# Loading the second expert's weights one block later, with one register load and one wait less, in an attention and mixture-of-experts kernel

### What is the reference?

```python
def _moe_ref(x, w_gate, w_output_gate, w1, w2):      # x (3072, 384), 8 experts, F = 1024
    logits = x @ w_gate
    e_idx = np.argmax(logits, axis=1)
    ...                                               # gate_w: softmax weight of the choice
    eom = 1.0 / (1.0 + np.exp(-(x @ w_output_gate)))
    for e in range(E):
        mask = e_idx == e
        h = np.maximum(x[mask] @ w1[e], 0.0)
        ye = h @ w2[e]
        out[mask] = gate_w[mask, None] * eom[mask, e, None] * ye

def reference(...):
    attn_out = _attn_ref(q, k, v, beta)               # y[t] = q[t] @ state, then the state takes in k[t], v[t]
    x = attn_out.transpose(0, 2, 1, 3).reshape(B * S, H * D)
    x = _moe_ref(x, ...)
    return _moe2_ref(x, ...)                          # soft slots: phi, w1, w2
```

### What does the change do?

The first choice of experts waits for one of GpSimd's constants instead of four. The second expert's two weight loads go from the routing block, where they stood ahead of the zeroed tails, to the experts block, behind the last four tails. The column at which an expert's result is written is read into a register only by ScalarE, which alone uses it; TensorE and VectorE make two register loads per expert instead of three.

```diff
@@ choose (Router)
         if b == 0:
-            dve.wait_ge(self.consts, 4)
+            dve.wait_ge(self.consts, 1)
@@ routing, block.sync
-            for e in range(2):
-                load(sp, e, w1[e], w2[e])
+            load(sp, 0, w1[0], w2[0])
             sp.wait_ge(ends_ready, 1)
             zero_tail(sp, 0, zeros, first_end)
@@ experts
-        def windows(eng, body, after=None):
+        def windows(eng, body, after=None, columns=False):
 ...
-                    start = eng.value_load(info[0:1, bass.ds(e, 1)], min_val=0, max_val=NTOK)
+                    if columns:
+                        start = eng.value_load(info[0:1, bass.ds(e, 1)], min_val=0, max_val=NTOK)
                     count = eng.value_load(info[0:1, bass.ds(e + E, 1)], min_val=1, max_val=TILES)
                     first = eng.value_load(info[0:1, bass.ds(e + 2 * E, 1)], min_val=0, max_val=TILES + E)
                     with eng.Fori(0, count) as i:
-                        col = nc.s_assert_within(
-                            eng.snap(start + i * WIN), 0, NTOK,
-                            skip_runtime_bounds_check_because="an expert's windows start within the tokens")
+                        col = None
+                        if columns:
+                            col = nc.s_assert_within(
+                                eng.snap(start + i * WIN), 0, NTOK,
+                                skip_runtime_bounds_check_because="an expert's windows start within the tokens")
                         body(pair, half, first + i, col)
@@ experts, block.sync
             for e in range(E // 2, E):
                 zero_tail(sp, e, zeros, late_ends)
+            load(sp, 1, w1[1], w2[1])
             load(sp, 2, w1s[0], w2s[0])
@@ experts, block.scalar
-            windows(act, body, after)
+            windows(act, body, after, columns=True)
```

### What does the profiler show before the change?

The page is one execution under the profiler, slowest core; times in us unless marked ns, Lnnn a source line. Parts: engine busy times, 40 slices in busy tenths (PEclk is TensorE's granted clock), DMA queues, the critical chain, the costliest instruction groups (busy, mean ns, idle before and its releaser), DMA issues. The chain is left out here.

```text
span 752.7 us, 23979 instructions
## 1 busy us (share of the span) xinstructions
PE 621.0 (83%) x10360; PEld 546.4 (73%) x10361; DVE 219.2 (29%) x511; ACT 186.5 (25%) x500; POOL 204.8 (27%) x518
## 2 busy tenths in 40 slices
PE   3548887789868898961499999999999999988864
PEld 2437776677757787741399999999999999955322
DVE  4334444455425424545011111111111111126104
ACT  5533443343524323332000000000001000023002
POOL 3385444553444552355000000000000000013650
PEclk9999788787868958975599999999999999999978
DMA  6777777766776533139867423223241505043967
GB/s 145 125 115 123 105 136 118 125 105 104 116 131 98 90 52 63 44 119 401 297 94 222 151 85 118 105 97 133 69 157 46 182 20 188 27 173 135 376 204 251
DMA packets 231360, 102.42 MB, mean 136 GB/s; under 512 B 197880, under 2 KB 223336, under 8 KB 231272
## 3 DMA queue, kind: packets, MB, share of 16 engines
q1 hardware_dynamic: 199712, 84.92, 43.9%
q10 hardware_dynamic: 29064, 10.69, 7.0%
q0 software_dynamic: 2496, 5.51, 2.0%
HBM read 78.90 MB, written 22.20 MB: 134 GB/s over the span
## 5 line engine op out<-in xcount | busy, mean ns | idle before, releaser
L1075 PE MATMUL ebank<-xsT,wb 128*128 x768 | 146.0, 351 | 3.8 <-issue 3.4
L1075 PEld LDWEIGHTS ebank<-xsT,wb 128*128 128x128 f32 x768 | 142.2, 193 | 5.7 <-issue 5.1
L1085 PE MATMUL ebank<-hT,wb 128*128 128x216 f32 x768 | 143.1, 346 | 0.0
L1085 PEld LDWEIGHTS ebank<-hT,wb 128*128 128x128 f32 x768 | 139.1, 190 | 0.0
L1136 DVE TENSOR_SCALAR hT<-ebank 128x432 f32<-128x432 f32 x48 | 29.2, 608 | 249.1 <-PE ebank L1075 249.1
L1455 POOL MEMSET own<- 128x8 f32 x1 | 0.1, 110 | 313.5 <-POOLq L984 313.5
L717 POOL TENSOR_TENSOR inv<-inv,tmp 128x15 f32<-128x15 f32 (+4 forms) x180 | 51.1, 284 | 14.1
L716 POOL TENSOR_TENSOR tmp<-consts_room,inv 128x15 f32<-128x15 f32 (+4 forms) x180 | 49.0, 272 | 13.3
L530 ACT ACTIVATE MB<-mask,bet 128x64 f32<-128x64 f32 x192 | 48.3, 336 | 0.0
L444 PE MATMUL apair<-TK,LP 64*64 64x32 f32 x768 | 31.6, 235 | 16.9 <-DMA TK<-inverse_rows 15.3
L444 PEld LDWEIGHTS apair<-TK,LP 64*64 64x64 f32 x768 | 28.3, 151 | 19.7 <-DMA TK<-inverse_rows 16.4
(11 more groups left out here) (262 smaller groups left out, 783.7 us busy)
## 6 DMA issues: line engine op xcount, KB each, us to landing
wb<-in_moe_w SPq DMA_DIRECT2D x26, 1536.0 KB, 10.2
lt_rows<-LP SPq DMA_DIRECT2D x48, 128.0 KB, 3.9
TK<-inverse_rows SPq DMA_DIRECT2D x12, 512.0 KB, 4.2
x_rows<-in_moe_w SPq DMA_DIRECT2D x4, 1536.0 KB, 14.2
xsT<-expert_rows ACTq DMA_DIRECT2D x18, 324.0 KB
k_sb<-in_k SPq DMA_DIRECT2D x48, 96.0 KB, 4.0
q_sb<-in_q SPq DMA_DIRECT2D x48, 96.0 KB, 3.0
v_sb<-in_v ACTq DMA_DIRECT2D x24, 192.0 KB, 4.8
```

What stands on the lines that cost most here:

```text
L1075: mm = pe.matmul(bank[b][:, at:at + WIN], wb1[:, half, i, f * P:(f + 1) * P], xt[:, bass.ds(slot, 1), i, :].rearrange("p o n -> p (o n)"), ...
L1085: mm = pe.matmul(bank[HB + d // PER][:, d % PER * WIN:(d % PER + 1) * WIN], wb2[:, half, f, d * P:(d + 1) * P], hT[:, f, :], start=(f == 0 ...
```

### How long did it take before?

| | before |
|---|---|
| median of 3 runs | 754.97 us |
| the profiled execution | 754.4 us, span 752.7 us |
| granted TensorE clock, mean | 0.893 |
| PE busy | 621.0 us, 83% |
| DVE, ACT, POOL busy | 219.2, 186.5, 204.8 us |
| DMA | 102.42 MB, mean 136 GB/s |
| last attention step ends, first routing work | about 332, 335.2 us |
| first window's rows issued, first product of the experts | 360.85, 370.14 us |
| last product copied in the experts | 664.9 us |

### What did the forecast say?

Behind the three places TensorE was taken to work almost without a gap, so gains reach the end: 2.0 + 4.9 + 1.1 = 8.0 us, from 754.97 to 747.0 us, range 743.5 to 751.0.

### Faster or slower?

Faster: a run takes 0.88% less time than it did.

The kernel after the change took 747.97 us, the median of 20 runs (741.50 to 756.04), against 756.88 us (749.97 to 760.73, 20 runs) for the kernel before. The ratio, from which disturbed runs are left out while the two medians keep them, is 0.9912, with a 95% interval of 0.9889 to 0.9936. That is 0.9 in 100, or about 6.7 us. The forecast of 747.0 us was met in its time and nearly in its size (8.0 us), though not in all its terms. A gain of 0.9% is within 1%, which the forecast gave 0.44; it gave 0.52 to faster by over 1%.

What follows compares the result with a forecast made beforehand.

Steps and rivals of the forecast that it cites:

- the attention: Expert choice inside the attention: VectorE stands 3.54 us for GpSimd's last constant, TensorE then 2.04 us; 2.0 us gained.
- the hand-over: Routing to experts: without the second expert's weights, the 7.6 us from last scatter to first window's load needs 2.7; 4.9 gained.
- the loop's start: Start of the experts' loop: TensorE stands 3.41 us over three register loads; one gone gains about 1.1 us, once.
- What bounds the kernel behind the hand-over: Behind the three places TensorE works almost without a gap until the end, so gains there should reach the end whole.
- the tails soon after: At the hand-over: first expert's weights in by about 346, zeroed tails soon after, last scatter then needing some 2.7 us.
- the later ones hide under running matmuls: In the experts' loop: register loads after the start cost nothing, so the 1.1 us gain comes only once.
- The way to slower: Experts' first windows: moved load and the next, 6.3 MB or 16 us, delay their rows, giving 763 us; given little chance.

### Why was the prediction right in sum and wrong in its terms?

The forecast was 747.0 us, 8.0 us less, from three terms: 2.0 us in the attention, 4.9 us at the hand-over, 1.1 us at the loop's start. Measured were 747.97 us and a ratio of 0.9912 [0.9889, 0.9936], about 6.7 us. The main cause is the second expert's weight load, 3.15 MB moved away from the scatters and the first window's rows: moved alone it gave a ratio of 0.9948 [0.9917, 0.9979], 3.9 us. The register loads gave about 2.0 us by the trace of a kernel with that change alone, whose ratio of 0.9992 [0.9957, 1.0028] is too wide to show it. The shorter wait gave nothing that could be measured. That the sum came out so near was in part luck: two terms were 2.0 and 3.2 us too large, and gains of 1.5, 1.1 and 1.2 us that no term counted made up for most of that.

**What bounds the kernel behind the hand-over: right.** TensorE works through the experts without a gap, and from the start of routing to the first product of the soft experts the trace of after is 6.26 us shorter, of which the gaps up to the first product give 4.0 us and the loop behind it 2.3 us.

**The attention, "I count 2.0 us gained on the chain": wrong.** The count took VectorE's 3.54 us and TensorE's 2.04 us of one execution for a fixed cost of the wait. With the wait shortened alone the ratio was 1.0017 [0.9984, 1.0051], which leaves room for a gain of 1.2 us at most. In its trace VectorE still stood 3.38 us for the first constant, and TensorE 1.87 us for VectorE, as GpSimd makes even that constant behind its last block inverse, whose place against the chain changes from run to run; TensorE then stood 1.81 us more for the last constant. In the trace of the kernel after the inverse came early and VectorE did not stand, so there the wait did go. With the wait put back into the changed kernel the ratio was 0.9912, the same as with it shortened. Nor are the 2.4 us by which the trace of after began routing earlier a sign of a gain: three traces with the long wait began it at 326.6, 333.0 and 333.0 us, against 332.9 after.

**The hand-over, "4.9 us gained": mechanism right, size off.** The forecast was that the gap from the last scatter's end to the load of the first rows, 7.6 us, would fall to 2.7. The full DMA engines did hold the last scatter, and the weights were a part of what filled them: with two experts' weights ahead the gap was 7.61, 8.33 and 7.82 us in three traces, with one moved away 5.93, 6.90 and 5.63. In the kernel after, the scatters' queue was the last at work, with 8.6% of the DMA engines' time from 355 to 357 us beside 1.3% of the tails'. But the gap from the last scatter's end to the issue of the rows fell from 7.61 to 5.93 us only, 1.7 us less, not to the 2.7 us forecast, a value for which no row was given. The step that failed is "the tails soon after": the zeroed tails of four experts were taken as done quickly once the weights were away, and they ran beside the scatters until the end. In the trace of after, from 347 to 350 us, when the first expert's weights were in, the share of the DMA engines was split so between SyncE's queue with the tails (q1) and that of the scatters (q0):

```profile
q1 hardware_dynamic: 324, 0.47, 47.7%
q0 software_dynamic: 111, 0.36, 40.2%
```

With three of the four tails moved out of the block as well (last scatter's end at 349.06 us, 1.8 us earlier), q1 has nothing from 347 to 350 us, and the gap fell to 1.68 us:

```profile
q0 software_dynamic: 187, 0.60, 52.9%
```

The Trainium skill, "DMA: Bandwidth & Descriptors", section "Queues, rings and completion order", says that each DMA engine takes turns between the queues that have work for it, packet by packet. The trace agrees as far as it goes: both queues moved data in the same 3 us, with 47.7 and 40.2% of the engines' time; from 351 to 353 us it was 54.2 and 33.6%. So the tails, issued while the scatters still ran, shared the engines with them. And their small rows left the scatters no more time than the weights' larger ones had: q0 had 42.0% from 350 to 353 us in the kernel before, beside q1 with 61.5% in packets of 4 KB, the weights'. The same page, section "Anatomy of one DMA", puts most of a DMA's fixed cost of about 2 us down to confirming the last write; the 1.68 us left with the tails away are of that size, and no run here divides them.

Two gains beside the gap were not in the sum and made up for most of what it lacked. The rows themselves came in 3.07 us, not 4.54, 1.5 us: in the kernel after, the tails' queue had 3.9% of the DMA engines' time beside them (357 to 360 us), in the kernel before 57.5% (361 to 365 us). And the first window ran 1.1 us faster: the granted clock went from half (1.2 GHz) to full (2.4 GHz) 3.6 us into the products, where it had taken 5.8. Both are in the trace of the load moved alone too (rows in 3.06 us, first window 1.3 us faster). The second is the less certain: with the load in its old place, the shorter wait alone and the register change alone had full clock after 4.3 and 5.1 us and first windows of 10.95 and 11.38 us, for 11.72 before and 10.64 after. What sets that moment was not tested. So the hand-over gave 4.2 us in the traces for the 4.9 forecast.

**The loop's start, "about 1.1 us, once" for one register load of three: near, but "the later ones hide under running matmuls" was wrong.** The first product came 0.82 us sooner behind the transposes. It stopped there because ScalarE's release of the first bank, behind its load of the second window, became the last to come (TensorE's 2.59 us, ended by ScalarE's queue); with three tails moved and that release set first it came 3.45 us behind the transposes, for 3.93. The later register loads did not hide at the three returns of the loop over pairs: windows of 18.51, 18.48 and 18.47 us between others of 18.10, and all 18.10 with two loads in place of three. That is another 1.17 us, and it also showed in the kernel with the register change alone, so neither the moved weights nor the wait had a part in it. The column's arithmetic left TensorE's and VectorE's queues together with the load, and which of the two mattered at the returns stays open. The sign was in the profile before: PEld's idle time in this group is 5.7 us there, PE's 3.8.

**The way to slower, moved weights that hold up the first windows' rows: did not happen.** The rows of the first window were already in when the moved load was issued (363.57 us, the transposes at 359.84), and in no trace did a window of the experts behind the first wait for rows or weights: all are 18.09 to 18.10 us apart but for the returns of the loop. The moved load itself was in at about 378 us, not by 375, and the second expert's first product came at 401.84.

**The sum.** 8.0 was forecast as 2.0 + 4.9 + 1.1; the traces show 0 + 4.2 + 2.0 = 6.2 us, and the timing 6.7 with 4.8 to 8.4 as its interval. The single changes add to less (3.9, -1.3 and 0.6 us by their ratios), but each of these is uncertain by 2.3 to 2.7 us, so they neither confirm nor contradict the sum.

### What carries over to other kernels?

When a block's end waits for scattered rows, count everything that shares the DMA engines until they land, the small transfers first, and not only the largest load. Before a wait is priced by its idle time in one trace, see what the waited-for engine does ahead of it: here the operand was made at the end of another engine's long work, and when that work ran late even its first part came late. And where a gain at one hand-over does not reach the end, look at the next releaser in program order: with three tails moved as well, an increment that stood after a wait for something else held TensorE's first product until 8.36 us behind the transposes. With the increment first it was 3.45 us, and the ratio went from 0.9934 [0.9890, 0.9978] to 0.9855 [0.9801, 0.9910].

### What did the runs show of the hardware that was not expected?

- Register work on TensorE's queue is not always hidden by 9 us of running matmuls: at a loop's return three register loads (0.30 us each at the median) and the column's arithmetic cost 0.37 to 0.43 us a window, two loads without it cost nothing. At the four other changes of expert the three loads cost nothing either.
- The first such loads of a block are slower than the rest, on TensorE's queue 0.72 to 1.14 us in the trace of before against 0.30.
- An indirect scatter of 128 rows (192 KB) was followed by the load that waits for it 1.68 us after its instruction's end with little beside it, 5.93 us beside four zeroed tails of 324 KB, and 7.61 us with an expert's 3 MB of weights more.
- In the attention the granted clock changes between half and full in stretches of a few microseconds, and not at the same places in two executions (full from 280.5 to 286 us and half from 288 to 294 in the trace of before; full from 280 to 300 after). The start of the routing block lay between 326.6 and 335.3 us in eight traces, and not by which wait the kernel had.
